# Block attention and mixture of experts: SBUF places on 64 bytes, another order of the seven products, combining spread over two steps, gate sums on GpSimd

## What was changed

Every tensor in SBUF is placed at a multiple of 64 bytes instead of 32. The SBUF allocator starts at byte 16481, so `x_hi`, `x_lo` and `ident` already began at multiples of 64; by the sizes in the code everything from `inv_wide` on (weights, hidden activations, q, k, v, probabilities, outputs) began 32 bytes past one. The seven products are taken in the order 1, 7, 6, 2, 4, 5, 3 instead of 1, 2, 7, 4, 5, 6, 3, and VectorE combines three of them in the first half of a block's first step, one at that step's end and three in the next step, instead of one and six in the first step. GpSimd sums the gate probabilities and multiplies them by the inverse; VectorE keeps the reciprocal, and the load of the gates is issued earlier.

```diff
--- before.py
+++ after.py
@@ -50,14 +50,15 @@
     ctx = ExitStack()
     with ctx:
         def place(name, shape, dt, offset):
-            size = (4 * int(np.prod(shape[1:])) + 31) // 32 * 32
+
+            size = (4 * int(np.prod(shape[1:])) + 63) // 64 * 64
             return nc.alloc_sbuf_tensor_at(name, list(shape), dt, offset=offset), offset + size
 
         def sem(name):
             return ctx.enter_context(nc.semaphore(name))
 
 
-        top = (nc.sbuf_base + 31) // 32 * 32
+        top = (nc.sbuf_base + 63) // 64 * 64
         x_hi, top = place("x_hi", [P, KC * N], F32R, top)
         x_lo, top = place("x_lo", [P, KC * N], F32R, top)
         ident, top = place("ident", [P, P], F32, top)
@@ -165,16 +166,20 @@
 
         FIRST_UP_BANK = 1
 
-        PRODUCTS = ((1, A11, B11), (2, A12, B21), (7, S3, T3), (4, A22, T4), (5, S1, T1), (6, S2, T2), (3, S4, B22))
+        PRODUCTS = ((1, A11, B11), (7, S3, T3), (6, S2, T2), (2, A12, B21), (4, A22, T4), (5, S1, T1), (3, S4, B22))
         FIRST_PART = 4
         P_BANK = {1: 0, 2: 1, 7: 2, 4: 4, 5: 5, 6: 6, 3: 7}
-        PLAIN_BANK = [P_BANK[p] for p, _, _ in PRODUCTS[:UNIT // P]]
+
+        PLAIN_IN = (1, 2, 7, 4)
+        PLAIN_BANK = [P_BANK[p] for p in PLAIN_IN]
 
         zeroed = sem("zeroed")
         ident_ready = sem("ident_ready")
         mask_ready = sem("mask_ready")
         gate_loaded = sem("gate_loaded")
-        gate_step = sem("gate_step")
+        gate_summed = sem("gate_summed")
+        gate_inverted = sem("gate_inverted")
+        gate_ready = sem("gate_ready")
         gates_kept = sem("gates_kept")
         gate_spread = sem("gate_spread")
 
@@ -300,8 +305,8 @@
 
 
         OUTS = 7
-        GATE_STEPS = 2 * E + 1
-        READ_BY = {2: 1, 6: 2, 7: 3, 4: 4, 5: 6, 3: 7}
+        FIRST_OUTS = 3
+        READ_BY = {6: 1, 7: 2, 2: 3, 4: 4, 5: 6, 3: 7}
 
         out_d = out.rearrange("(t p) d -> p t d", p=P)
 
@@ -380,10 +385,10 @@
 
             sp.dma_start(qk_raw[0][:, 0:QW], qk[0, :, 0:QW]).then_inc(q_loaded, 16)
             sp.dma_start(qk_raw[0][:, QW:QK], qk[0, :, QW:QK]).then_inc(k_loaded, 16)
+            sp.dma_start(gate_raw[:, :, :], gates).then_inc(gate_spread, 16)
             load_qk(1)
             load_v(0)
             load_v(1)
-            sp.dma_start(gate_raw[:, :, :], gates).then_inc(gate_spread, 16)
             load_qk(2)
             for p in range(2, PAIRS):
                 if p + 1 < PAIRS:
@@ -394,7 +399,7 @@
                     load_w1(1)
                     load_w2(0)
                 if p == 3:
-                    sp.wait_ge(gate_step, GATE_STEPS)
+                    sp.wait_ge(gate_ready, 1)
                     sp.dma_start(gates_d.rearrange("e (p t) -> p e t", p=P), gate_own[:, :, :]).then_inc(gates_kept, 16)
                 if p == 4:
                     sp.wait_ge(gates_kept, 16)
@@ -426,6 +431,21 @@
             nc.gpsimd.memset(prob_sum[:, FULL, 1, 0:1], 1.0)
             nc.gpsimd.memset(probs[FULL][:, :, :], 0.0).then_inc(zeroed, 1)
 
+            def sum_gates():
+                pool.wait_ge(gate_spread, 16)
+                nc.gpsimd.tensor_tensor(gate_sum[:, :], gate_raw[:, 0, :], gate_raw[:, 1, :], ALU.add).then_inc(gate_summed, 1)
+                for e in range(2, E):
+                    pool.wait_ge(gate_summed, e - 1)
+                    nc.gpsimd.tensor_tensor(gate_sum[:, :], gate_sum[:, :], gate_raw[:, e, :], ALU.add).then_inc(gate_summed, 1)
+                pool.wait_ge(gate_summed, E - 1)
+                nc.gpsimd.tensor_scalar(gate_sum[:, :], gate_sum[:, :], EPS, 1.0, ALU.add, ALU.mult).then_inc(gate_summed, 1)
+
+            def own_gates():
+                pool.wait_ge(gate_inverted, 1)
+                for e in range(E):
+                    last = nc.gpsimd.tensor_tensor(gate_own[:, e, :], gate_raw[:, e, :], gate_inv[:, :], ALU.mult)
+                last.then_inc(gate_ready, 1)
+
             def split_qk(p):
                 r = p % 2
                 pool.wait_ge(qk_loaded[r], 16 * ((p + 1) // 2 if r else p // 2))
@@ -486,7 +506,10 @@
                     pool.wait_ge(x_done[LAST], PAIRS)
                 nc.gpsimd.memset(w2_hi[r][:, ZERO, :].bitcast(F32), 0.0).then_inc(zeros_ready, 1)
 
+            sum_gates()
             for t in range(PAIRS + 1):
+                if t == 2:
+                    own_gates()
                 if 0 < t < PAIRS:
                     widen_inverse(t - 1)
                 if t > 0:
@@ -583,7 +606,7 @@
                 rows = token_blocks[b][1] // (2 * P)
                 act.wait_ge(product_done, products(STAGES * (b + 1) - 1, place_in(1)))
 
-                wait(act, p_out, OUTS * (b - 2) + 2 if b > 1 else 0)
+                wait(act, p_out, OUTS * (b - 2) + READ_BY[2] if b > 1 else 0)
                 nc.scalar.copy(p1_kept[:, 0:rows, :],
                                banks[:, P_BANK[1], 0:rows * HD].rearrange("p (t d) -> p t d", d=HD)).then_inc(p1_out, 1)
 
@@ -746,19 +769,9 @@
                 nc.vector.tensor_tensor(w2_lo[r][:, T1:, :], w2_raw[r][:, T1:, :], w2_hi[r][:, T1:ZERO, :].bitcast(F32),
                                         ALU.subtract).then_inc(sums_ready, 1)
 
-            def own_gates():
-                dve.wait_ge(gate_spread, 16)
-                nc.vector.tensor_tensor(gate_sum[:, :], gate_raw[:, 0, :], gate_raw[:, 1, :], ALU.add).then_inc(gate_step, 1)
-                for e in range(2, E):
-                    dve.wait_ge(gate_step, e - 1)
-                    nc.vector.tensor_tensor(gate_sum[:, :], gate_sum[:, :], gate_raw[:, e, :], ALU.add).then_inc(gate_step, 1)
-                dve.wait_ge(gate_step, E - 1)
-                nc.vector.tensor_scalar_add(gate_sum[:, :], gate_sum[:, :], EPS).then_inc(gate_step, 1)
-                dve.wait_ge(gate_step, E)
-                nc.vector.reciprocal(gate_inv[:, :], gate_sum[:, :]).then_inc(gate_step, 1)
-                dve.wait_ge(gate_step, E + 1)
-                for e in range(E):
-                    nc.vector.tensor_tensor(gate_own[:, e, :], gate_raw[:, e, :], gate_inv[:, :], ALU.mult).then_inc(gate_step, 1)
+            def invert_gate_sum():
+                dve.wait_ge(gate_summed, E)
+                nc.vector.reciprocal(gate_inv[:, :], gate_sum[:, :]).then_inc(gate_inverted, 1)
 
             def hidden(s, g):
                 b, e = s // STAGES, s % STAGES // STAGES_OF_EXPERT
@@ -819,9 +832,9 @@
                 kept["c11"], kept["c12"] = halves[0][:, :, 0:HD], halves[0][:, :, HD:DM]
                 kept["c21"], kept["c22"] = halves[1][:, :, 0:HD], halves[1][:, :, HD:DM]
                 for i in which:
-                    dst, src, p, op, made = (("c11", "p1", 2, ALU.add, 0), ("u2", "p1", 6, ALU.add, 0),
-                                             ("u3", "u2", 7, ALU.add, 2), ("c21", "u3", 4, ALU.subtract, 3),
-                                             ("c22", "u3", 5, ALU.add, 3), ("u4", "u2", 5, ALU.add, 2),
+                    dst, src, p, op, made = (("u2", "p1", 6, ALU.add, 0), ("u3", "u2", 7, ALU.add, 1),
+                                             ("c11", "p1", 2, ALU.add, 0), ("c21", "u3", 4, ALU.subtract, 2),
+                                             ("c22", "u3", 5, ALU.add, 2), ("u4", "u2", 5, ALU.add, 1),
                                              ("c12", "u4", 3, ALU.add, 6))[i]
                     dve.wait_ge(p1_out, b)
                     dve.wait_ge(product_done, products(STAGES * (b + 1) - 1, place_in(p)))
@@ -846,6 +859,7 @@
             nc.vector.tensor_tensor(qk_lo[0][:, QW:QK], qk_raw[0][:, QW:QK], qk_hi[0][:, QW:QK].bitcast(F32),
                                     ALU.subtract).then_inc(qk_first_lo, 1)
             dve.wait_ge(zeroed, 2)
+            invert_gate_sum()
 
             for t in range(PAIRS + 1):
                 now, before, earlier = t < PAIRS, t > 0, t > 1
@@ -894,8 +908,6 @@
                     add_eps(t)
                     inverse(t)
                     transposed_lo(t, 2, 0)
-                if t == 0:
-                    own_gates()
             w1_lo_of(1)
             hidden(0, 1)
             add_output(2, PAIRS - 1, 1)
@@ -905,40 +917,41 @@
 
             for s in range(STEPS):
                 b, i = s // STAGES, s % STAGES
+
+                first_outs, last_outs = i == 0 and b > 1, i == 1 and b > 1
                 if plain(s):
                     if s > 0:
                         hidden(s, 0)
                         h_lo_of(s, 0)
                         if s + 1 < STEPS:
                             w1_lo_of(s + 1)
-                        if i == 0:
-                            combine(b - 1, (0,))
                         if s < STAGES:
                             w2_sums(s)
-                    if s > 0:
+                        if first_outs:
+                            combine(b - 1, range(FIRST_OUTS))
+                        if last_outs:
+                            combine(b - 1, range(FIRST_OUTS + 1, OUTS))
                         hidden(s, 1)
```

(18 more changed lines are left out.)

## The computation

```python
scores = scale * np.matmul(q, k.transpose(0, 1, 3, 2))
mask = block_i >= block_j                      # blocks of 64 positions
scores = np.where(mask, scores, -1000000000.0)
scores = scores - np.max(scores, axis=-1, keepdims=True)
attn = np.exp(scores)
attn = attn / (np.sum(attn, axis=-1, keepdims=True) + 1e-09)
x = np.matmul(attn, v)                         # then (tokens, 512)
...
p = domain_probs / (domain_probs.sum(-1, keepdims=True) + 1e-09)
for e in range(E):
    h = np.maximum(x @ w1[e], 0.0)
    out += p[:, e:e + 1] * (h @ w2[e])
```

## Where the time went without the edit

| | |
|---|---|
| median of three runs | 1001.88 us (998.66 to 1002.95) |
| the profiled execution | 999.17 us, span 997.4 us |
| TensorE busy | 972.8 us (98%), 6054 matmuls |
| VectorE busy | 719.3 us (72%) |
| ScalarE busy | 492.8 us (49%) |
| GpSimd busy | 165.5 us (17%) |
| chain that ended last | TensorE 89%, VectorE 5%, ScalarE 2% |
| granted TensorE clock, mean | 0.997 of full speed |

### Its profile

The page is one execution under the profiler, slowest core; times in us unless marked ns, Lnnn a source line. Parts: engine busy times, 40 slices in busy tenths (PEclk is TensorE's granted clock), DMA queues, the critical chain, the costliest instruction groups (busy, mean ns, idle before and its releaser), DMA issues.

```text
span 997.4 us, 15749 instructions
## 1 busy us (share of the span) xinstructions
PE 972.8 (98%) x6054; PEld 843.9 (85%) x6054; DVE 719.3 (72%) x1187; ACT 492.8 (49%) x929; POOL 165.5 (17%) x202
## 2 busy tenths in 40 slices
PE   6999999999999999999999999999999999999998
PEld 5888888878888888898899888998889988998886
DVE  6999999986766676666666866766776666667664
ACT  5999999853343334433433333343433333343543
POOL 7588888720000000000000000000000000000000
PEclk8999999999999999999999999999999999999999
DMA  3242334037555558765665675665667566566553
GB/s 103 80 120 78 82 99 151 18 115 252 182 176 191 206 187 253 248 216 176 204 213 177 225 250 194 193 214 183 196 228 229 178 209 206 188 192 199 181 173 124
DMA packets 71003, 176.75 MB, mean 177 GB/s; under 512 B 27024, under 2 KB 27536, under 8 KB 70928
## 3 DMA queue, kind: packets, MB, share of 16 engines
q1 hardware_dynamic: 70928, 175.73, 54.9%
HBM read 154.18 MB, written 21.53 MB: 176 GB/s over the span
## 4 chain that ended last, share of the span: by engine, by line
PE 89%; DVE 5%; ACT 2%; issue 2%; DMA 1%; DVEq 0%; ACTq 0%
PE banks L1023 39%; PE banks L1163 24%; PE banks L1128 12%; PE banks L983 5%; PE banks L1004 5%; PE banks L964 3%; ACT probs L523 1%; DMA w_raw<-w 1%; DVE x_sum L701 1%; ACT x_moved L534 1%; DVE h_lo L811 1%; PE banks L1015 1%; DVE w_lo L727 1%; DVE pT_lo L691 1%; DVE h_sum L780 1%
## 5 line engine op out<-in xcount | busy, mean ns | idle before, releaser
L570 ACT CAST h_hi<-h_sum 128x512 fp32r<-128x512 f32 (+2 forms) x208 | 132.7, 638 | 316.9 <-DVE h_sum L780 207.8
L1023 PE MATMUL banks<-x_lo,w_hi 128*128 128x512 f32 (+1 forms) x640 | 240.2, 375 | 7.0 <-DVE h_sum L780 6.5
L1023 PE MATMUL banks<-x_hi,w_lo 128*128 128x512 f32 (+1 forms) x640 | 238.3, 372 | 0.0
L1023 PE MATMUL banks<-x_hi,w_hi 128*128 128x512 f32 (+1 forms) x640 | 238.0, 372 | 0.0
L780 DVE SCALAR_TENSOR_TENSOR h_sum<-banks,gate 128x512 f32<-128x512 f32 (+1 forms) x160 | 102.0, 637 | 178.0 <-PE banks L1023 177.8
L1163 PE MATMUL banks<-w_hi,h_lo 128*128 128x256 f32 (+1 forms) x672 | 192.2, 286 | 0.2
L1163 PE MATMUL banks<-w_lo,h_hi 128*128 128x256 f32 x672 | 189.5, 282 | 0.0
L1163 PE MATMUL banks<-w_hi,h_hi 128*128 128x256 f32 x672 | 189.4, 282 | 0.0
L811 DVE TENSOR_TENSOR h_lo<-h_sum,h_hi 128x512 fp32r<-128x512 f32 (+2 forms) x208 | 140.5, 714 | 36.7 <-ACT h_hi L570 31.3
L1023 PEld LDWEIGHTS banks<-x_lo,w_hi 128*128 128x128 f32 x640 | 120.6, 188 | 30.9 <-DVE h_sum L780 7.5
L1023 PEld LDWEIGHTS banks<-x_hi,w_hi 128*128 128x128 f32 x640 | 120.4, 188 | 23.0
(11 more groups left out here) (92 smaller groups left out, 1363.3 us busy)
## 6 DMA issues: line engine op xcount, KB each, us to landing
w_raw<-w SPq DMA_DIRECT2D x160, 512.0 KB, 3.7
w_hi<-sums_d SPq DMA_DIRECT2D x48, 512.0 KB, 5.6
w_lo<-sums_d SPq DMA_DIRECT2D x48, 512.0 KB, 6.5
qk_raw<-qk SPq DMA_DIRECT2D x15, 608.0 KB, 3.9
sums_d<-w_hi SPq DMA_DIRECT2D x16, 512.0 KB, 4.4
sums_d<-w_lo SPq DMA_DIRECT2D x16, 512.0 KB, 5.2
v_raw<-v SPq DMA_DIRECT2D x32, 160.0 KB, 2.9
gate<-gates_d SPq DMA_DIRECT2D x16, 256.0 KB, 6.1
```

What stands on the lines that cost most here:

```text
L570: nc.scalar.copy(h_hi[r][:, first:end, 0:half], h_sum[r][:, first:end, 0:half]).then_inc(h_hi_done, 1)
L1023: last = nc.tensor.matmul(banks[:, up_bank(s, g), 0:size], a[r][:, g, c * P:(c + 1) * P], b[:, x], start=c == 0 and i == 0, stop=c == KC - ...
```

## A guess before measuring

The prediction took TensorE to bound the kernel in the block products, busy for 972.8 of 997.4 us. Its sum was 1001.9 - 5 - 1 - 2 = 993.9, rounded to 994 us, range 966 to 1003 us.

## Measured

The kernel needs nearly the same time, 0.46% less.

| | before | after |
|---|---|---|
| median | 1000.77 us (11 runs) | 996.22 us (11 runs) |
| range | 998.35 to 1003.44 | 993.11 to 998.60 |
| ratio | | 0.9954, 95% interval 0.9941 to 0.9968 |
| span of the profiled execution | 997.4 us | 993.4 us |

The kernel is 0.46% faster, 4.6 us at the median. The medians of before come from the runs made beside the changed kernel.

The account below looks back on a forecast made before the run.

Parts of the forecast that it names:

- the gates: At the kernel's start, the gates' sums leave VectorE: worth about 1 us.
- the spread additions: At the ends of token blocks, spreading VectorE's combining additions removes 5 us of TensorE's 6.5 us of waits.
- the alignment: In TensorE's matmuls, operands placed at multiples of 64 bytes: 2 us gain as the likeliest, called the open term.
- nearly fits: In a block's first steps, two more additions (1.4 us) fill VectorE's 1.84 us gap; three (2.1 us) move to the next step.
- The strongest way to end slower: Additions ahead of weight split and second activation hold TensorE about 1 us more at six places, ending near 1008 us.
- Product 6 as the third: In the block products, its low parts end at 585.11 us and are needed near 587.2: no new wait.
- 30 us with a chance of 0.2: Rival for all 6054 matmuls: operands start sooner, 5 ns each, 30 us in all, ending near 970 us; chance 0.2.

## Looking back

### Why the time fell by 4.6 us, and where the prediction's terms were off

The main cause of the measured gain is the move of the gates' sums off VectorE. With this move alone the kernel took 994.75 us, 5.8 us less than before (ratio 0.9942, interval 0.9925 to 0.9958), at least as much as the whole change gave (0.9954, 0.9941 to 0.9968). Nine small operations kept VectorE for 3.0 us at 15.7 to 18.7 us, when it had to find the row maxima of the second pair. ScalarE's exponentials and TensorE's transposes waited for these, and after TensorE's 3.0 us wait the granted clock stood at 0.50 until 25 us, which by the traces cost 2.4 us more.

The prediction said 994 us, faster, within 966 to 1003 us; it came out at 996.2 against 1000.8. The time lies 2 us from the forecast, but that is in part luck. The forecast gain was 8 us and the measured one 4.6, and by the parts measured alone its terms were off in both directions: the gates by 4.8 us too little, the spread additions by 6.3 and the alignment by 2.9 us too much.

- *The gates' sums leave VectorE at the start, worth about 1 us.* This term was mis-sized: it measured 5.8 us alone. The kernel before had a wait of 3.0 us on exactly this path, with a granted clock of 0.50 behind it. The prediction took all its waits from one row of the list of TensorE's waits, that on the hidden activations (6.5 us in five), and didn't ask what ended the second row, which was the longest single wait of all.
- *Spreading the additions takes away the waits at the ends of blocks, 5 us of the 6.5.* At the boundaries the mechanism was right: 1.9, 1.9 and 1.8 us are won at three of them, 5.6 together. That is more than the waits of 4.4 us that lay there, as VectorE's split of the weights came sooner too; the other 2.1 of the 6.5 us lie in the first block, where nothing is combined, and stayed. The net was not right. With the reordering alone the kernel measured 1.0013 of before (1.0002 to 1.0025), no gain. The step that failed is that the work moved to the next step "nearly fits": it was weighed in a middle block, where a step takes 10.6 us, and not in the last block of half size, where one takes about 5.8 us. There two things go wrong. The additions hold the next activation, and TensorE waits 1.3 us one group after the wait that was removed. And the last addition, for which the second of two stores of 512 KB waits, ends only when the next weights should be loaded; these weights stand behind that store on SyncE and are issued 2.8 us late, and then they land 5.8 us after their issue instead of 3.5. TensorE stands for 3.4 us and then runs at the lower clock for 3.4 us. With these stores issued two steps later the changed kernel took 991.57 us, 0.991 of before, 4.4 us better than without. The strongest way to end slower was named as additions that hold TensorE for about 1 us; the wait of 1.3 us is one such, but the larger loss came through SyncE and the DMA queue, which weren't named.
- *Product 6 as the third: no new wait.* That held; none of TensorE's waits in the middle blocks is for the low parts.
- *The alignment: 2 us as the likeliest, 30 us with a chance of 0.2.* It gave no gain: with the alignment alone the kernel measured 1.0009 of before (0.9996 to 1.0022). The traces put a small loss in its place. A middle block's last 25 up groups with the down products between them take 133.36 us in each of the three kernels with places at multiples of 64, and 132.86 in each of the three with 32; over the kernel that is an estimated 1.5 us. The 512-column up matmuls start 232.6 ns apart against 233.1, so the 5 ns of each matmul that don't scale with the columns aren't owed to the 32-byte places. Why the down matmuls are slower at multiples of 64 stays open.

The parts measured alone add up to -0.58 + 0.13 + 0.09 = -0.36%, and the whole is -0.46% (-0.59 to -0.32), so no part works through another as far as these runs can tell. How the loss of 4.4 us divides between the wait and the lower clock behind it was not separated by a run; the trace puts 3.4 us in the wait and a further 1.2 us in the group of matmuls behind it.

The Trainium skill ("DMA: Bandwidth & Descriptors", section "Queues, rings and completion order") says that each DMA engine consumes the descriptors of a queue in ring order. The trace fits: the weights issued right behind the two stores took 2.3 us longer to land (5.8 us) than the same weights with no store just ahead of them (3.5 us). The other 2.8 us of their delay arose before their issue, on SyncE.

### What to carry to other kernels

In a kernel that is 98% busy, look at every wait of the busy engine, however early, and at the granted clock behind it: a wait of 3.0 us cost 5.4 here, and its cause was nine operations that no share of busy time would show. Where work is moved to a later step, check it in the shortest step that it will meet, and check which transfers are released by it: a store that gets ready later holds back the next load of the same issuing engine, here by 2.8 us, and then slows it. A sum that comes out right can hide errors of both signs; only the parts run alone showed it. And a whole time that can't be told from zero can still hold a steady effect: 0.50 us in each middle block, the same in every trace.

### What the runs showed of the hardware that was not expected

- Small VectorE operations stretch greatly beside GpSimd. The four products of 128x18 elements (the gates) took 0.165 to 0.707 us in the kernel before and 0.164 to 1.374 us in the kernel with the alignment alone; with all nine gate operations VectorE was held 4.4 us there instead of 3.0, and TensorE's wait grew from 3.0 to 4.4 us. The Trainium skill ("SBUF — State Buffer", section "Who interferes with whom") says that a VectorE instruction with two SBUF inputs contends with a GpSimd instruction that reads SBUF; the trace fits, as GpSimd was busy almost without a gap in that stretch, but no run took GpSimd away.
- The same products on GpSimd took 0.231 to 0.239 us each (the kernel with the gates alone), below their mean on VectorE in the kernel before (0.35 us).
- Where the operands start makes a small, steady difference to TensorE. With all places at multiples of 64 bytes instead of 32, the 256-column down matmuls start 119.8 ns apart instead of 119.2 and the 512-column up matmuls 232.6 instead of 233.1.
- A wait of 3.4 us in the last block was followed by 3.4 us at the lower clock in the changed kernel, and by 6.8 us in the kernel with the reordering alone (its granted clock was 0.50 in the stretches from 914 to 920 us). The price of the same wait differs from one execution to another.
